# Routed expert stage: searches and row lists placed 14 parts later, gathers issued behind the low weights, first expert's rows turned block by block

### What does this kernel compute?

```python
cap = N // E                                    # 3072 / 8 = 384
logits = x @ w_gate
order = np.argsort(-logits.flatten())
for idx in order:
    tok, e = (int(idx) // E, int(idx) % E)
    if assigned[tok] >= 0 or counts[e] >= cap:
        continue
    assigned[tok] = e
    counts[e] += 1
for e in range(E):
    mask = assigned == e
    h = np.maximum(x[mask] @ w1[e], 0.0)        # 384 -> 1024
    out[mask] = h @ w2[e]                       # 1024 -> 384
```

### What was edited?

For the experts 2 to 6 the last two search steps and all that follows them, down to the row list, move 14 parts later, from the slot before into the expert's own list slot: `ties` from the last part before `TURNED` of the slot before to part 9, `ranks` from behind part 42 to part 14, `numbers` from part 10 to part 24. What stood between the slots 0 and 1 (`ties(2)`, `ranks(2)`) goes to the same places. In slot 0 the search of expert 1 is one step further when the products start, and its steps come three parts earlier. VectorE's order follows. GpSimd issues a slot's gathers behind the low weights of the whole expert and the first two of the next, instead of behind the sixth of the expert. The first expert's gathered blocks get a semaphore each and are turned one block after the other, in place of one tile of 128 columns after the other with all blocks landed, and VectorE makes their low parts straight from PSUM.

```diff
 # ScalarE, first expert
             for c in range(KC):
-                rows(0, c)
+                eng.wait_ge(g_t, c + 1)
+                eng.activation(xs_hi[:, c, 0:CAP], ps[:, (6, 4, 5)[c], 0:CAP], ACT.Copy).then_inc(g_full, 1)
 # GpSimd
                 for b in range(QB):
...
-                                           in_offset=...(ap=idx[:, s, b:b + 1], axis=0)).then_inc(g_in, 16)
+                                           in_offset=...(ap=idx[:, s, b:b + 1], axis=0)).then_inc(g_one[b] if s == 0 else g_in, 16)
             def slot(s):
                 if s > 0:
                     scatter(s - 1, 2 * s)
-                weights(s, LOOK)
-                weights(s, LOOK + 1)
-                if s + 1 < E2:
-                    gather(s + 1, [(p_tk, 2 * s + 1)])
-                for f in range(LOOK + 2, FT):
+                for f in range(LOOK, FT):
                     weights(s, f)
                 if s + 1 < E2:
-                    for f in range(LOOK):
+                    weights(s + 1, 0)
+                    weights(s + 1, 1)
+                    gather(s + 1, [(p_tk, 2 * s + 1)])
+                    for f in range(2, LOOK):
                         weights(s + 1, f)
                     for c in range(KC):
                         rows(s + 1, c)
             weights(0, 0)
             gather(0, [(x2_out, OUT2)])
-            weights(0, 1)
-            for c in range(KC):
-                rows(0, c)
-            for f in range(2, LOOK):
+            for f in range(1, LOOK):
                 weights(0, f)
 # VectorE
+            def first_rows(c):
+                eng.wait_ge(g_full, c + 1)
+                eng.tensor_tensor(xs_lo[:, c, 0:CAP], ps[:, (6, 4, 5)[c], 0:CAP], xs_hi[:, c, 0:CAP].bitcast(fp32), ALU.subtract).then_inc(g_lo, 1)
-            def around(s):
...
+            def tail(s):
+                find(s, 5); low_part(s - 1, 0); judge(s, 5); close(s); low_part(s - 1, 1)
+                if s < E2 - 2:
+                    again()
+                low_part(s - 1, 2); settle(s); remove(last=(s == E2 - 2))
+                place(s); low_part(s - 1, 3); spots(0, 2); low_part(s - 1, 4); spots(2, KC)
+            def head(s):
+                find(s + 1, 0); low_part(s - 1, 5); judge(s + 1, 0); number(s)
+                find(s + 1, 1); judge(s + 1, 1); low_part(s - 1, 6)
+                find(s + 1, 2); judge(s + 1, 2); find(s + 1, 3); low_part(s - 1, 7)
+                judge(s + 1, 3); find(s + 1, 4); judge(s + 1, 4)
...
+            for s in range(2, E2 - 2):
+                tail(s)
+                head(s)
+            tail(E2 - 2)
 # TensorE, first expert
-            for t in range(3):
+            for t in range(4):
                 counts(1, t)
                 narrowed(1, t)
-            for c in range(KC):
-                gathered(0, c)
+            for b in range(QB):
+                eng.wait_ge(g_one[b], 16)
+                for c in range(KC):
+                    t = eng.transpose(ps[:, (6, 4, 5)[c], b * P:(b + 1) * P], xg[:, b, c * P:(c + 1) * P], ident)
+                    if b == QB - 1:
+                        t.then_inc(g_t, 1)
             products(0, 0, 2)
...
-            products(0, 9, 13)
+            products(0, 6, 10)
             ties(1)
-            products(0, 13, 18)
+            products(0, 10, 15)
             ranks(1)
-            products(0, 18, 28)
+            products(0, 15, 25)
             numbers(1)
...
 # TensorE, steady slot
-                products(s - 1, 0, 10)
-                numbers(s)
...
-                products(s - 1, at_part, TURNED - 1)
-                ties(s + 1)
-                products(s - 1, TURNED - 1, TURNED)
+                products(s - 1, 0, 1)
+                counts(s, 4)
+                products(s - 1, 1, 2)
+                narrowed(s, 4)
+                products(s - 1, 2, 5)
+                counts(s, 5)
+                products(s - 1, 5, 6)
+                narrowed(s, 5)
+                products(s - 1, 6, 9)
+                ties(s)
+                products(s - 1, 9, 14)
+                ranks(s)
+                products(s - 1, 14, 24)
+                numbers(s)
+                products(s - 1, 24, 27)
+                counts(s + 1, 0)
...
+                products(s - 1, 36, TURNED)
                 gathered(s, 0)
                 gathered(s, 1)
...
-                ranks(s + 1)
...
-            ties(2)
-            ranks(2)
```

More of the change, by code:

```diff
@@ L267, in layered_mixture_kernel @@
         g_in = sem("g_in")
+        g_one = [sem(f"g_one{b}") for b in range(QB)]
         g_t = sem("g_t")
@@ L572, in gather @@
                     eng.indirect_dma_start(out=xg[:, b, :], out_offset=None, in_=x2_rows,
-                                           in_offset=bass.IndirectOffsetOnAxis(ap=idx[:, s, b:b + 1], axis=0)).then_inc(g_in, 16)
+                                           in_offset=bass.IndirectOffsetOnAxis(ap=idx[:, s, b:b + 1], axis=0)).then_inc(g_one[b] if s == 0 else g_in, 16)
             def rows(s, c):
@@ L981, in remove @@
                 step(eng.tensor_copy(taken_p, taken[:]))
-            def around(s):
+            def tail(s):
+                find(s, 5)
+                low_part(s - 1, 0)
+                judge(s, 5)
+                close(s)
+                low_part(s - 1, 1)
+                if s < E2 - 2:
+                    again()
+                low_part(s - 1, 2)
+                settle(s)
+                remove(last=(s == E2 - 2))
                 place(s)
+                low_part(s - 1, 3)
                 spots(0, 2)
-                low_part(s - 1, 0)
+                low_part(s - 1, 4)
                 spots(2, KC)
-                low_part(s - 1, 1)
+            def head(s):
                 find(s + 1, 0)
-                low_part(s - 1, 2)
+                low_part(s - 1, 5)
                 judge(s + 1, 0)
@@ L994, in around @@
                 find(s + 1, 1)
-                low_part(s - 1, 3)
                 judge(s + 1, 1)
+                low_part(s - 1, 6)
                 find(s + 1, 2)
@@ L999, in around @@
                 find(s + 1, 3)
-                low_part(s - 1, 4)
+                low_part(s - 1, 7)
                 judge(s + 1, 3)
@@ L1003, in around @@
                 judge(s + 1, 4)
[L1004 to L1008, removed]
             step(eng.tensor_scalar(keys[:], keys[:], 0.0, None, ALU.add))
@@ L1038, in _ @@
             find(1, 4)
+            for c in range(KC):
+                first_rows(c)
             low_part(0, 0)
@@ L1053, in _ @@
             spots(2, KC)
+            low_part(0, 5)
+            number(1)
             find(2, 0)
-            low_part(0, 5)
             judge(2, 0)
-            number(1)
             find(2, 1)
+            low_part(0, 6)
             judge(2, 1)
             find(2, 2)
-            low_part(0, 6)
             judge(2, 2)
+            low_part(0, 7)
             find(2, 3)
-            low_part(0, 7)
             judge(2, 3)
[L1066 to L1089, removed]
+            find(2, 4)
+            judge(2, 4)
+            for s in range(2, E2 - 2):
+                tail(s)
+                head(s)
+            tail(E2 - 2)
             step(eng.tensor_reduce(left[:], om[:, 0:E2 - 1], AX.X, ALU.add))
             eng.tensor_scalar(eids[:, E2 - 1:E2], left[:], -float(sum(range(E2))), None, ALU.add).then_inc(r_e, 1)
-            low_part(E2 - 3, 1)
+            low_part(E2 - 3, 5)
             number(E2 - 2)
@@ L1095, in _ @@
             eng.tensor_tensor_scan(cum[:, 1, 1:TILES + 1], ones_p, own_t[:], 0.0, ALU.mult, ALU.add).then_inc(r_as, 1)
-            low_part(E2 - 3, 2)
-            low_part(E2 - 3, 3)
+            low_part(E2 - 3, 6)
             place(E2 - 1)
             spots(0, 2)
-            low_part(E2 - 3, 4)
+            low_part(E2 - 3, 7)
             spots(2, KC)
-            for f in range(5, FT):
-                low_part(E2 - 3, f)
             low_part(E2 - 2, 0)
@@ L1347, in gathered @@
                 if c == 0:
-                    eng.wait_ge(g_in, s * (16 * QB) + 16 * QB)
+                    eng.wait_ge(g_in, s * (16 * QB))
                 eng.wait_ge(m_lo, s * FT + (c + 1))
@@ L1360, in up_part @@
                     eng.wait_ge(g_full, s * KC + max(c + 1, 2))
-                    eng.wait_ge(g_lo, s * KC + (c + 1))
+                    eng.wait_ge(g_lo, s * KC + max(c + 1, 2))
                 m = three(ps[:, 4 + f % SLOTS, 0:CAP], w_hi[:, f, c * P:(c + 1) * P], w_lo[:, f, c * P:(c + 1) * P],
@@ L1421, in _ @@
             late_down(58, TD * FT)
-            for t in range(3):
+            for t in range(4):
                 counts(1, t)
                 narrowed(1, t)
-            for c in range(KC):
-                gathered(0, c)
+            for b in range(QB):
+                eng.wait_ge(g_one[b], 16)
+                for c in range(KC):
+                    t = eng.transpose(ps[:, (6, 4, 5)[c], b * P:(b + 1) * P], xg[:, b, c * P:(c + 1) * P], ident)
+                    if b == QB - 1:
```

(88 more changed lines are left out.)

### What does the profiler show before the change?

One profiled execution on the slowest core, in us unless ns is written; L12 is line 12 of the kernel. 1 busy time (PEld: TensorE's weight loads), 2 busy tenths in 40 slices (PEclk: granted clock), 3 DMA queues, 4 the chain that ended last, 5 costly groups with the idle time before them and its releaser, 6 DMA issues.

```text
span 1249.2 us, 22921 instructions
## 1 busy us (share of the span) xinstructions
PE 1184.3 (95%) x8662; PEld 1061.9 (85%) x8662; DVE 603.3 (48%) x1612; ACT 305.2 (24%) x669; POOL 361.8 (29%) x286
## 2 busy tenths in 40 slices
PE   4788999999999999999999999999998789999997
PEld 3666999999899999999999999998786678888997
DVE  8999221222322222224444287877563566665511
ACT  5676111111111111111111111112102123333552
POOL 5676300004300001700000520000005346666884
PEclk9999999999999999999999999999996789999999
DMA  7776100001100000300000100000031333343531
GB/s 268 251 269 241 52 0 0 0 0 50 51 0 0 0 0 0 114 0 13 13 12 0 31 20 25 25 25 26 1 128 45 121 110 102 124 132 97 170 102 38
DMA packets 29709, 82.93 MB, mean 66 GB/s; under 512 B 3936, under 2 KB 8416, under 8 KB 29664
## 3 DMA queue, kind: packets, MB, share of 16 engines
q1 hardware_dynamic: 26592, 72.89, 17.5%
q0 software_dynamic: 3072, 9.44, 2.3%
HBM read 72.88 MB, written 9.44 MB: 66 GB/s over the span
## 4 chain that ended last, share of the span: by engine, by line
PE 81%; DVE 9%; issue 5%; POOL 3%; ACT 1%; DMA 0%; DVEq 0%; ACTq 0%; POOLq 0%
PE ps L1183 26%; PE ps L1185 25%; PE ps L1184 25%; PE ps L1304 2%; POOL w_lo L566 1%; DVE ks L662 1%; DVE att L695 1%; DVE rs L667 1%; DVE own L685 1%; DVE st L677 1%; DVE xs L703 1%; POOL xg L572 1%; PE ps L1318 1%; PE ps L1251 1%; PE ps L1352 0%
## 5 line engine op out<-in xcount | busy, mean ns | idle before, releaser
L746 DVE SCALAR_TENSOR_TENSOR h_lo<-ps,h_hi 128x512 fp32r<-128x512 f32 x176 | 121.6, 692 | 403.5 <-ACT h_hi L429 403.0
L1183 PE MATMUL ps<-w_hi,h_hi 128*128 128x384 f32 x904 | 310.4, 343 | 1.6 <-DVE h_lo L746 1.5
L1185 PE MATMUL ps<-w_hi,h_lo 128*128 128x384 f32 x904 | 304.8, 337 | 0.0
L1183 PE MATMUL ps<-xs,w_hi 128*128 (+2 forms) x768 | 297.3, 387 | 7.9 <-POOL w_lo L566 6.4
L1184 PE MATMUL ps<-w_lo,h_hi 128*128 128x384 f32 x904 | 304.2, 337 | 0.0
L1185 PE MATMUL ps<-xs,w_lo 128*128 (+2 forms) x768 | 294.5, 383 | 0.0
L1184 PE MATMUL ps<-xs,w_hi 128*128 (+2 forms) x768 | 294.2, 383 | 0.0
L429 ACT ACTIVATE h_hi<-ps 128x512 fp32r<-128x512 f32 x176 | 105.5, 600 | 626.2 <-PE ps L1185 626.2
L566 POOL TENSOR_TENSOR w_lo<-w_raw,w_hi 128x768 fp32r<-128x768 f32 x64 | 116.1, 1836 | 260.6 <-ACT w_hi L449 260.3
L499 POOL TENSOR_TENSOR w_hi<-w_raw,zero_t 128x768 fp32r<-128x768 f32 x28 | 41.1, 1468 | 510.3 <-PE ps L1185 510.3
L1183 PEld LDWEIGHTS ps<-w_hi,h_hi 128*128 128x128 f32 x904 | 170.5, 189 | 8.7 <-issue 1.9
(11 more groups left out here) (176 smaller groups left out, 1071.2 us busy)
## 6 DMA issues: line engine op xcount, KB each, us to landing
w_raw<-experts SPq DMA_DIRECT2D x96, 384.0 KB, 3.1
rkv<-rkv_tok SPq DMA_DIRECT2D x24, 576.0 KB, 4.4
rk<-rk_t SPq DMA_DIRECT2D x24, 512.0 KB, 3.5
x_rows<-x_tok SPq DMA_DIRECT2D x4, 768.0 KB, 3.5
gate_two<-w_gate_rows SPq DMA_DIRECT2D x4, 384.0 KB, 3.2
w_raw<-w_gate_rows SPq DMA_DIRECT2D x8, 192.0 KB, 2.3
x_rows<-x_tok SPq DMA_DIRECT2D x8, 192.0 KB, 2.1
xg<-x_rows,idx POOLq DMA_INDIRECT x24, 3.2
```

The source lines that it names most:

```text
L746: eng.scalar_tensor_tensor(out=h_lo[:, f % SLOTS, :], in0=ps[:, 4 + f % SLOTS, :], scalar=0.0, in1=h_hi[:, f % SLOTS, :].bitcast(fp32), op ...
L1183: eng.matmul(out, a_hi, b_hi_, start=first, stop=False)
L1185: return eng.matmul(out, a_lo, b_hi_, start=False, stop=last)
```

### How long did it take before?

| | before |
| --- | --- |
| time, median of 3 runs | 1253.47 us (1249.67 to 1253.87) |
| the profiled execution's own time | 1250.98 us |
| its span in the profile | 1249.2 us |
| TensorE (PE) busy | 1184.3 us, 95% of the span |
| VectorE (DVE) busy | 603.3 us, 48% |
| GpSimd (POOL) busy | 361.8 us, 29% |
| ScalarE (ACT) busy | 305.2 us, 24% |
| chain that ended last, by engine | PE 81%, DVE 9%, issue 5%, POOL 3%, ACT 1% |
| TensorE busy from 600 to 900 us | 300.0 of 300 us, granted clock 1.00 |
| from 900 to 950 us | 44.63 of 50 us, granted clock 0.95 |
| from 950 to 1020 us | 57.40 of 70 us, granted clock 0.70 |
| from 1020 to 1170 us | 148.82 of 150 us, granted clock 1.00 |
| from 1170 to 1250 us | 70.25 of 80 us, granted clock 0.97 |

### Did it help?

The edit cost 2.2% of the run time.

| | before | changed |
| --- | --- | --- |
| time, median | 1251.57 us (4 runs, 1245.21 to 1253.87) | 1277.85 us (4 runs, 1270.89 to 1281.65) |
| ratio | | 1.0221 (95% interval 1.0189 to 1.0253): slower |
| profiled execution, its span | 1250.98 us, 1249.2 us | 1277.4 us, 1275.6 us |

A forecast was written before the change was run, and what follows sets the result against it. The prediction took TensorE to bound the routed stage, busy 148.8 of 150 us from 1020 to 1170 us. It summed 1253 - 18 (gain) + 9 (cost) = 1244 us, range 1236 to 1254.

The forecast's parts named there:

- both stalls at the first experts: Between 940 and 1020 us: 6.4 us for a low weight, 3.1 us plus some 1 us for expert 2's ties and ranks; both should go.
- the cost: Slots 1 to 4: about 2 us of new wait in each, and 1 us in the next; 9 us in all.
- The forecast's way to a slower kernel: Gathered rows miss part 39 in all six slots, lowering the clock: some 5 us a slot beside the 9, giving 1265 us.
- the first chain: Slots 1 to 4, VectorE's chain to ranks: 6.0 us with one more low part, against eight parts, 4.7 us.
- the second: Slots 1 to 4, VectorE from the ranks scan to the last one-hot: 6.9 us, against ten parts of about 0.55 us.
- The gathers' room: From the list to part 39: the gathers still have about 10 us, counted as just enough.
- The gain: First two experts, 940 to 1020 us: 16.5 us from stalls and clock, 1.5 us from the first rows; 18 us.
- the 3 us forecast for the clock: After each of the two stalls, the granted clock is 0.50 for about 10 us; an estimated 3 us lost each time.
- Turning the first rows by blocks: At the first expert's rows, 2.9 us: turning by blocks, with one split fewer on the way, saves an estimated 1.5 us.

### Why was the prediction wrong?

**What was right.** It named the place of the gain and that of the loss: both stalls at the first experts go, and the slots that followed get new waits before `ranks` and `numbers`. The stall of 6.4 us behind GpSimd's gathers went, and so did the waits for ties and ranks between slot 0 and slot 1.

**The main cause.** The later lists left VectorE too little time. Only the row list moved 14 parts later; the ranks before it moved 19 and the last search step 21, so between the last search step and the row list 18 parts were left in a steady slot, where the kernel before had 25; at 0.52 us for a part at full clock that is 3.6 us of room. So TensorE, which had been full at 36 us a slot, stood 1.3 + 1.3 + 0.7 = 3.3 us in each of four slots, and in three of them its granted clock fell from 1.00 to between 0.88 and 0.92. Slots 2 to 4 went from 107.7 to 130.2 us, a loss of 22.5 us: 9.4 us of it more standing and 13.1 us the same work at the lower clock (busy 107.2 to 120.3 us). Slots 5 and 6 lost 12.8 us more. With the GpSimd order of the change alone, slots 2 to 4 stayed at 36 us each. With the search one step earlier, the last two gathers first and one VectorE instruction, which GpSimd held up, put in another form, the waits there came down to 0.4 us, the slots to 36.1 us with the clock at 1.00, and the time to 1244.01 us.

**The step that failed: the cost.** The prediction put it at "about 2 us of new wait in each of four slots, and 1 us in the next", 9 us in all. Slots 2 to 6 alone lost 35.4 us. Four things were missing:
- The clock was charged only to the old long stalls, as a gain, and not to the new short waits, which in slots 2 to 4 came with 13.1 us more of busy time. This is the largest miss. The forecast's way to a slower kernel did have clock falls, but only behind rows gathered too late in all six slots, which happened in two. It was also added up wrong: 5 us in each of six slots beside the 9 give 1253 - 18 + 9 + 30 = 1274 us and not 1265. That 1274 lies near the measured 1277.85 us is luck.
- The waits were under-sized, 3.3 us a slot against about 2. The chains' lengths were read well (6.0 and 6.9 us forecast, 5.9 and 6.9 us measured). By the prediction's own figures (8 parts, 4.7 us, for the first chain; ten parts of 0.55 us for the second) the waits before the ranks and before the row list are 1.3 and 1.4 us, and 1.3 and 1.3 us came; "about 2 us" for both is too low a sum. The third wait, 0.7 us for a search step that VectorE makes behind a low part, was not seen.
- The gathers' room, about 10 us until part 39, where the gathered rows are turned, was worked out for the slots 1 to 4 and taken for all. There it did suffice: no wait for rows shows in them. In slots 5 and 6 no search of a further expert stands between the list and part 39, TensorE reaches part 39 sooner, and it stood 3.0 and 2.9 us for rows. When those two gathers were issued ahead of the next expert's low weights, slots 5 and 6 gave back 6.5 us.
- The moved work itself was not counted in slots 5 and 6. At a clock of 1.00, with those two gathers first, TensorE was still busy 57.5 us there, against 53.8 us before: 3.8 us of their 12.8 us are search and list matmuls that had stood in earlier slots.

**The gain was half of what was forecast**, 9.1 us in the first two slots against 18 us. Slot 1 gave about what was forecast for it: its stall (4.6 us of standing) went, and its busy time fell by 3.0 us as the clock went from 0.88 to 1.00; the new waits of 3.3 us took part of that back, and 4.3 us were left. Slot 0 is where the gain failed. The forecast had its stall of 6.4 us go and put no new wait there, but TensorE stood 7.1 us in it, against 7.3 us before: above all 1.2 us before the second half (`narrowed`) of each of two search steps, 0.5 us before the ranks, 2.8 us before the row list and 1.2 us before the first half (`counts`) of a search step. About half of the 2.8 us is a VectorE instruction that makes search keys, which took 1.43 us there instead of 0.18 us while GpSimd made low weights. Its clock stayed low (0.75 against 0.73), so little or nothing of the 3 us forecast for the clock came back. The 4.8 us that slot 0 gained are almost all shorter busy time (49.8 to 45.3 us), with 81 of its 428 matmuls gone to other places. Turning the first rows by blocks, forecast at 1.5 us, gave nothing: the nine turns ran in one go, from 948.9 us, behind a search step that now stands ahead of them, and the first products began 0.6 us later than before (952.4 against 951.8 us).

**What stays open.** Why equal waits bring a fall in one slot and none in another: in the changed kernel slot 1 had the same three waits as slot 2 and kept 1.00. In the run with the last two gathers first, slots 2 to 4 kept their three waits too, and took about 7 us less in all than in the changed kernel. So how much of the 13.1 us belongs to these waits in every execution is not settled. The granted clock also differs between executions of one program: with only the GpSimd order changed, ten executions took 1251.85 to 1261.30 us, the shortest at a mean clock of 0.984 and the longest at 0.975. That every fall needs a wait is not shown either: in the fastest run the clock fell in slot 1 with no wait over 0.3 us before it. That waits bring falls rests on taking waits away (6.8 us of them, and 6.8 us of busy time went with them); no run added waits to a kernel without them.

### What carries over to other kernels?

Where one engine is full, work that feeds it may be moved later only as far as the longest chain behind it still fits between the two places where it is used; count that chain and the covering work in microseconds, on both sides, in every kind of slot, the last ones too. Price a new wait on TensorE at more than its length: here 9.4 us of standing came with 13.1 us of the same matmuls at a lower clock. When a move changes which instructions of two engines run at the same time, look for tiny instructions that have become long.

### What did the runs show of the hardware that was not expected?

A VectorE instruction of 0.18 us that makes search keys, from SBUF to SBUF (`tensor_scalar`, 128 x 24), took up to 3.7 us when it began while GpSimd was making low weights, and ended when one of these did. In the kernel before with only the GpSimd order changed, another such instruction took 7.09 us, against 3.58 us in the kernel before. There the gathers had cut GpSimd's four low weights in two pairs; without that cut it waited for all four. VectorE's timeline of that run:

```profile
1163.31 7.09 DVE L1093 TENSOR_SCALAR own_t<-taken 128x24 bf16<-128x24 f32 x1
```

and GpSimd's:

```profile
1163.22 7.14 POOL L566 TENSOR_TENSOR w_lo<-w_raw,w_hi 128x768 fp32r<-128x768 f32 x4
```

Both ended within 0.1 us of each other, and TensorE stood 4.2 us for it. With a column in PSUM as a second operand (`scalar_tensor_tensor`) the instruction for the keys took 0.18 us in all seven calls of one run, three of them inside stretches of four low weights (the last at 1123.3 us, with GpSimd at work from 1119.7 to 1126.9 us). The Trainium skill says in "SBUF — State Buffer", section "SBUF: two separate sides", that a GpSimd instruction and a VectorE instruction in a two-port mode or with two SBUF inputs share a pair of ports as an exclusive lock: whichever starts first has it for its whole length, and the other is blocked meanwhile. The trace agrees with the blocking; in which mode VectorE ran, no run shows. Several GpSimd instructions back to back can be waited out, and not only the one that is running, as the 7.09 us show. It is not always so: with the search one step earlier two calls for the keys took 1.87 us and ended with the third of four low weights, though the fourth followed at once.
